# The second FFN's first product by Strassen's seven block products, and the low halves of G made ahead of the first slot

**Trace summary.** The page is one execution under the profiler, slowest core; times in us unless marked ns, Lnnn a source line. Parts: engine busy times, 40 slices in busy tenths (PEclk is TensorE's granted clock), DMA queues, the critical chain, the costliest instruction groups (busy, mean ns, idle before and its releaser), DMA issues.

```text
span 995.8 us, 11169 instructions
## 1 busy us (share of the span) xinstructions
PE 977.7 (98%) x4184; PEld 788.9 (79%) x4184; DVE 579.0 (58%) x951; ACT 425.3 (43%) x722; POOL 357.4 (36%) x328
## 2 busy tenths in 40 slices
PE   7989999999999999999999999999999999999998
PEld 3567888887778888888888888888888888888886
DVE  4678899886488888885343434343343434344333
ACT  4566667765367676665222222222222222222211
POOL 4479799865178787674010011001001100100000
PEclk9999999999999999999999999999999999999999
DMA  8512100100121211101001101010110101001001
GB/s 279 161 48 51 42 1 1 42 1 0 58 73 33 74 32 42 42 1 47 37 1 42 41 1 42 1 42 1 42 41 1 42 1 42 1 1 41 1 1 42
DMA packets 16998, 37.17 MB, mean 37 GB/s; under 512 B 3779, under 2 KB 11203, under 8 KB 16190
## 3 DMA queue, kind: packets, MB, share of 16 engines
q1 hardware_dynamic: 16944, 36.46, 10.9%
HBM read 24.10 MB, written 12.34 MB: 37 GB/s over the span
## 4 chain that ended last, share of the span: by engine, by line
PE 71%; DVE 0%; issue 0%
PE PS L408 24%; PE PS L407 24%; PE PS L409 24%; DVE y L805 0%; DVE a_sb L834 0%
## 5 line engine op out<-in xcount | busy, mean ns | idle before, releaser
L408 PE MATMUL PS<-g_hi,wo_lo 128*128 128x502 f32 x768 | 300.5, 391 | 0.0
L407 PE MATMUL PS<-g_lo,wo_hi 128*128 128x502 f32 x768 | 299.7, 390 | 0.4 <-issue 0.4
L409 PE MATMUL PS<-g_hi,wo_hi 128*128 128x502 f32 x768 | 299.5, 390 | 0.0
L1012 POOL TENSOR_TENSOR g_lo<-h,g_hi 128x502 fp32r<-128x502 f32 x192 | 248.8, 1318 | 106.2 <-ACT g_hi L655 105.5
L667 ACT ACTIVATE h<-PS 128x502 f32<-128x502 f32 x192 | 113.6, 592 | 381.1 <-PE PS L409 381.1
L860 DVE CAST g_hi<-h 128x502 fp32r<-128x502 f32 x192 | 80.6, 420 | 291.0 <-PE PS L409 291.0
L407 PEld LDWEIGHTS PS<-g_lo,wo_hi 128*128 128x128 f32 x768 | 145.0, 189 | 32.3 <-issue 0.8
L408 PEld LDWEIGHTS PS<-g_hi,wo_lo 128*128 128x128 f32 x768 | 145.0, 189 | 30.5
L409 PEld LDWEIGHTS PS<-g_hi,wo_hi 128*128 128x128 f32 x768 | 145.0, 189 | 29.9
L650 ACT ACTIVATE PS<-h,slope 128x502 f32<-128x502 f32 x192 | 123.8, 677 | 80.5 <-DVE h L842 80.5
L847 DVE SCALAR_TENSOR_TENSOR h<-PS,sign,h 128x502 f32<-128x502 f32 x192 | 133.3, 736 | 20.7 <-ACT PS L650 20.7
(11 more groups left out here) (101 smaller groups left out, 878.8 us busy)
## 6 DMA issues: line engine op xcount, KB each, us to landing
x_scratch<-y SPq DMA_DIRECT2D x12, 502.0 KB, 2.6
x_in<-x_scratch SPq DMA_DIRECT2D x6, 1004.0 KB, 4.7
out_dram<-y SPq DMA_DIRECT2D x12, 502.0 KB, 3.1
xin<-xfold_dram SPq DMA_DIRECT2D x4, 1032.0 KB, 8.2
stage<-w_out_dram SPq DMA_DIRECT2D x16, 256.0 KB, 2.7
w_raw<-w_in_dram SPq DMA_DIRECT2D x8, 256.0 KB, 8.9
stage<-w_in_dram SPq DMA_DIRECT2D x8, 256.0 KB, 4.0
xin<-xfold_dram SPq DMA_DIRECT2D x2, 975.6 KB
```

The source lines that it names most:

```text
L407: nc.tensor.matmul(dst, a_hi, b_lo, start=first, stop=False)
L408: nc.tensor.matmul(dst, a_lo, b_hi, start=False, stop=False)
L409: last = nc.tensor.matmul(dst, a_hi, b_hi, start=False, stop=final)
L1012: nc.gpsimd.tensor_tensor(g_lo[:, i, s, :], h[:, i, s, :], g_hi[:, i, s, :].bitcast(F32), ALU.subtract).then_inc(lo1_done, 1)
```

**Starting point.**

| | before |
|---|---|
| median of 3 runs | 996.01 us |
| the profiled execution's own time | 997.61 us |
| its span | 995.8 us |
| TensorE (PE) busy | 977.7 us, 98%, 4184 matmuls |
| VectorE (DVE) busy | 579.0 us, 58% |
| ScalarE (ACT) busy | 425.3 us, 43% |
| GpSimd (POOL) busy | 357.4 us, 36% |

**Computes.**

```python
X = np.fft.fft(np.fft.fft(x, axis=1), axis=2).real      # x: 2 x 3008 x 256, float32
x = X.reshape(6016, 256)
h = x @ w_in                                            # 256 x 2048
x = (np.maximum(h, 0) + alpha * np.minimum(h, 0)) @ w_out     # first FFN, w_out 2048 x 256
h = x @ w_in2                                           # 256 x 2048
return (h * (1 / (1 + np.exp(-h)))) @ w_out2            # second FFN
```

**Change tried.** Two slots of the second FFN make a pair p. Its first product, 2 x 2 blocks of w_in2 by 2 x 2 blocks of the input (depth by side), takes seven block products in place of eight, by Strassen's algorithm in the form with 15 sums: four sums of weight blocks (S1 to S4), four of input blocks (T1 to T4), and seven sums of products, of which two are accumulated in PSUM. Each block product is still three matmuls of halves. The weights' sums are made by GpSimd while w_in2 is split, in chunks 3 and 4 of the first FFN; the inputs' sums by VectorE, one chunk ahead; the sums of products by VectorE, with one product copied out of PSUM by ScalarE. The high half of the hidden layer moves from VectorE to ScalarE, the low half to GpSimd. A slot's second product is cut into shares of six matmuls, in the order in which the blocks get ready. w_out2 is split during chunk 0 of the second FFN, one piece per pair. Apart from that, the low halves of G's pieces 0 to 2 are made by VectorE and that of piece 3 by GpSimd, all ahead of the first slot; before, VectorE made piece 0 and GpSimd the others between the slots of chunk 0. Places in SBUF and the loads follow.

```diff
+        A11, A12, A22, S1, S2, S3, S4 = range(NA)
+        A21 = 3
+        B11, B21, B22, T1, T2, T3, T4 = range(NX)
+
+        BX, BY, BV, BZ = 6, 7, 4, 5
+        PRODUCTS = ((A11, B11, BX, False), (S2, T2, BY, False), (S1, T1, BV, False), (S3, T3, BZ, False),
+                    (A12, B21, BX, True), (S4, B22, BV, True), (A22, T4, BZ, True))
+
+        READY = ((1, 1), (0, 0), (0, 1), (1, 0))
+        SUM_OF = (3, None, 4, 5)
+
+        DIFFS = (T1, T3, T2, T4)
...
+            def product(c, p, n):
+                a, b, to, more = PRODUCTS[n]
+                q = c * NPAIR + p
+                if p == 0:
+                    pe.wait_ge(x3_lo_done, NX * (c + 1))
+
+                if to == BX:
+                    pe.wait_ge(p1_out, q + 1) if more else q and pe.wait_ge(silu_done, 4 * (q - 1) + 2)
+                elif to == BY:
+                    q and pe.wait_ge(sum_done, 5 * (q - 1) + 1)
+                elif to == BV:
+                    pe.wait_ge(sum_done, 5 * q + 2) if more else q and pe.wait_ge(sum_done, 5 * (q - 1) + 4)
+                else:
+                    pe.wait_ge(sum_done, 5 * q + 3) if more else q and pe.wait_ge(sum_done, 5 * (q - 1) + 5)
+                hi, lo, _, _ = x3_of(c)
+                three(PS[:, to, 0:CW], wi2_hi[:, p, a, :], wi2_lo[:, p, a, :], hi[:, b, :], lo[:, b, :],
+                      first=not more, done=prod_done, more=more)
+
+
+            def share(c, p, n, first, final):
+                q = c * NPAIR + p
+                i, s = READY[n]
+                if c == 0 and n == 0:
+                    pe.wait_ge(wo2_lo_done, p + 1)
+                if p == 0 and first:
+                    kind, was = (2, c - 1) if c else (1, NC - 1)
+                    pe.wait_ge(y_act, 2 * y_count(kind, was) + y_step(kind, s))
+                    pe.wait_ge(y_dve, 2 * y_count(kind, was) + y_step(kind, s))
+                pe.wait_ge(lo2_done, 4 * q + n + 1)
+                for t in range(KT):
+                    w = slice((2 * p + i) * D + t * P, (2 * p + i) * D + (t + 1) * P)
+                    last = three(PS[:, 2 * s + t, 0:CW], wo2_hi[:, w], wo2_lo[:, w], g_hi[:, i, s, :], g_lo[:, i, s, :],
+                                 first=first and p == 0, final=final and p == NPAIR - 1)
+                last.then_inc(y2_done, 1)
+
+            def phase2(c):
+                for p in range(NPAIR):
+                    before = (c, p - 1) if p else (c - 1, NPAIR - 1)
+                    if c == 0 and p == 0:
+                        pe.wait_ge(g_done, halves(NC - 1, FT - 2, 1))
+                        product(c, p, 0)
+                        product(c, p, 1)
+                        second_product(NC - 1, FT - 2)
+                        pe.wait_ge(g_done, halves(NC - 1, FT - 1, 1))
+                        product(c, p, 2)
+                        product(c, p, 3)
+                        second_product(NC - 1, FT - 1)
+                        for n in range(4, 7):
+                            product(c, p, n)
+                        continue
+                    for n in range(4):
+                        product(c, p, n)
+                    share(*before, 0, True, False)
+                    share(*before, 1, True, False)
+                    for n in range(4, 7):
+                        product(c, p, n)
+                    share(*before, 2, False, True)
+                    share(*before, 3, False, True)
...
+            def split_wo2_hi(q):
+                n = N_WO1 + NPAIR + q
+                act.wait_ge(stage_moved[n % 4], stage_count(n))
+                if q == 0:
+                    act.wait_ge(ab_done, halves(NC - 1, FT - 1, 1))
+                nc.scalar.activation(wo2_hi[:, q * PIECE:(q + 1) * PIECE], stage[:, n % 4, :], ACT.Copy).then_inc(wo2_hi_done, 1)
...
+                for p in range(NPAIR):
+                    q = c * NPAIR + p
+                    if p == 1:
+                        evacuate(*((2, c - 1) if c else (1, NC - 1)))
+                    act.wait_ge(prod_done, 7 * q + 1)
+                    if q:
+                        act.wait_ge(sum_done, 5 * (q - 1) + 1)
+                    nc.scalar.activation(sums[:, 0, :], PS[:, BX, 0:CW], ACT.Copy).then_inc(p1_out, 1)
+                    for n, (i, s) in enumerate(READY):
+                        if SUM_OF[n]:
+                            act.wait_ge(sum_done, 5 * q + SUM_OF[n])
+                            nc.scalar.activation(h[:, i, s, :], h[:, i, s, :], ACT.Silu).then_inc(silu_done, 1)
+                        else:
+                            act.wait_ge(prod_done, 7 * q + 5)
+                            if q:
+                                act.wait_ge(lo2_done, 4 * (q - 1) + n + 1)
+                            else:
+                                act.wait_ge(lo1_done, halves(NC - 1, FT - 2 + i, s))
+                            nc.scalar.activation(h[:, i, s, :], PS[:, BX, 0:CW], ACT.Silu).then_inc(silu_done, 1)
+
+                        if q:
+                            act.wait_ge(y2_done, 4 * (q - 1) + n + 1)
+                        else:
+                            act.wait_ge(y1_done, halves(NC - 1, FT - 2 + i, 1))
+                        act.wait_ge(silu_done, 4 * q + n + 1)
+                        nc.scalar.activation(g_hi[:, i, s, :], h[:, i, s, :], ACT.Copy).then_inc(hi2_done, 1)
+                    if c == 0:
+                        split_wo2_hi(p)
+                    if c < NC - 1 and 2 <= p < 6:
+                        for n in range(2 * (p - 2), min(2 * (p - 1), NX)):
+                            split_x3_hi(c + 1, n)
...
-            def G_split_lo_first():
+            def G_split_lo(n):
                 for r in range(2):
-                    dve.wait_ge(G_hi_done, r + 1)
-                    nc.vector.tensor_tensor(G_lo[:, r, 0:PIECE], w_raw[:, 0, r, :], G_hi[:, r, 0:PIECE].bitcast(F32),
-                                            ALU.subtract).then_inc(G_lo_first, 1)
+                    dve.wait_ge(G_hi_done, 2 * n + r + 1)
+                    ns = slice(n * PIECE, (n + 1) * PIECE)
+                    nc.vector.tensor_tensor(G_lo[:, r, ns], w_raw[:, n, r, :], G_hi[:, r, ns].bitcast(F32),
+                                            ALU.subtract).then_inc(G_lo_dve, 1)
...
+            def x3_differ(c, n):
+                _, _, raw, b12 = x3_of(c)
+                a, b = {T1: (b12, raw[:, B11, :]), T3: (raw[:, B22, :], b12), T2: (raw[:, B22, :], raw[:, T1, :]),
+                        T4: (raw[:, B21, :], raw[:, T2, :])}[n]
+                dve.wait_ge(x3_in, 48 * (c + 1))
+                if n in (T2, T4):
+                    dve.wait_ge(x3_diff, 4 * c + {T2: DIFFS.index(T1), T4: DIFFS.index(T2)}[n] + 1)
+                nc.vector.tensor_tensor(raw[:, n, :], a, b, ALU.subtract).then_inc(x3_diff, 1)
...
-                for f in range(FT):
-                    i = f % 2
-                    was = slot_before(2, c, f)
-                    dve.wait_ge(y1_done if was[0] == 1 else y2_done, halves(was[1], was[2], 1))
-                    if f == LAG - 1:
-                        evacuate(*before(2, c))
-                    for s in range(2):
-                        dve.wait_ge(silu_done, halves(c, f, s))
-                        nc.vector.tensor_copy(g_hi[:, i, s, :], h[:, i, s, :]).then_inc(hi2_done, 1)
-                        dve.wait_ge(hi2_done, halves(c, f, s))
-                        nc.vector.tensor_tensor(g_lo[:, i, s, :], h[:, i, s, :], g_hi[:, i, s, :].bitcast(F32),
-                                                ALU.subtract).then_inc(lo2_done, 1)
+                p1, u2, u4 = (sums[:, n, :] for n in range(3))
+                for p in range(NPAIR):
+                    q = c * NPAIR + p
+                    if p == 1:
+                        evacuate(*((2, c - 1) if c else (1, NC - 1)))
+
+                    def block_free(n):
+                        i, s = READY[n]
+                        if q:
+                            dve.wait_ge(lo2_done, 4 * (q - 1) + n + 1)
+                        else:
+                            dve.wait_ge(lo1_done, halves(NC - 1, FT - 2 + i, s))
+
+                    dve.wait_ge(p1_out, q + 1)
+                    dve.wait_ge(prod_done, 7 * q + 2)
+                    nc.vector.tensor_tensor(u2, p1, PS[:, BY, 0:CW], ALU.add).then_inc(sum_done, 1)
+                    dve.wait_ge(sum_done, 5 * q + 1)
+                    dve.wait_ge(prod_done, 7 * q + 3)
+                    nc.vector.tensor_tensor(u4, u2, PS[:, BV, 0:CW], ALU.add).then_inc(sum_done, 1)
+                    dve.wait_ge(sum_done, 5 * q + 2)
+                    dve.wait_ge(prod_done, 7 * q + 4)
+                    block_free(0)
+                    nc.vector.tensor_tensor(h[:, 1, 1, :], u4, PS[:, BZ, 0:CW], ALU.add).then_inc(sum_done, 1)
+                    if c < NC - 1 and p in (2, 3):
+                        x3_differ(c + 1, DIFFS[2 * (p - 2)])
+                        x3_differ(c + 1, DIFFS[2 * (p - 2) + 1])
```

(225 more changed lines are left out.)

194 lines of the change are left out of this document (111 added, 83 removed).

**Estimate beforehand.** The prediction took TensorE to bound the kernel wherever the change acts. From 996.0 us it subtracted 32.8 for fewer matmuls and 5.5 for G's low halves, then added 10 for w_out2's split: 968 us, range 960 to 977.

**Effect.** Change in run time: -3.2%.

| | before | after |
|---|---|---|
| median | 996.18 us (995.71 to 996.72, 4 runs) | 963.69 us (962.91 to 965.77, 4 runs) |
| ratio | 1 | 0.9676, 95% interval 0.966 to 0.9691 |
| span of the profiled execution | 995.8 us | 961.6 us |
| TensorE matmuls | 4184 | 4040 |
| GpSimd busy | 357.4 us | 640.2 us |

The kernel became 32.5 us faster. The profiled executions lie 34.2 us apart, because the one of before took 997.61 us, 1.4 us above its median. The matmuls' lines have new numbers: L454 to L456 are the three of `three` (L407 to L409 before), L1180 is GpSimd's low half of w_out2, L1228 that of the hidden layer. Per pair VectorE makes five sums of products (40 of its 46 operations in a chunk), and three of the seven products, not two (A12 B21, S4 B22 and A22 T4, those with True), are accumulated in PSUM.

A forecast was written before the change was run, and what follows sets the result against it.

The forecast's parts named there:

- 144 matmuls at 0.228 us, 32.8 us: Second FFN: three of 48 matmuls fewer in each of 48 pairs of slots, taking 32.8 us off the path.
- The extra work: Second FFN: new sums on VectorE and one more ScalarE copy per pair cause no expected wait in chunks 1 to 5.
- The strongest way to slower: Second FFN: longer chain about 1 us late in 40 more pairs, giving 1008 us; slower by over 0.2% had chance 0.04.
- G's low halves early, 5.5 us: Early in the kernel: three waits, 4.8 us, and about 1.8 us of reduced clock removed; of 6.6 us, 5.5 counted.
- the 4.8 us in which VectorE stood idle: Before VectorE's first split: an idle time of 4.8 us into which making G's low halves early would fit.
- A loss of 10 us in the second FFN's first chunk: Second FFN's first chunk: splitting w_out2 after each pair's last low half costs 9 us, plus 1 us for the clock.
- forecast 3 with the backlog: First pair of the second FFN's first chunk: 3 us lost, with evacuation and backlog on top of the chain.
- forecast 0.9: Seven pairs with w_out2's split: 0.9 us lost in each, a chain of about 3.6 us against 2.7 us of cover.
- forecast 1: Second FFN's first chunk: 1 us allowed for a clock that may fall.

**Why the prediction was right.**

The main cause: TensorE has no gap in the steady chunks of the second FFN, so their time is their number of matmuls, and the seven-product form takes 24 of 384 from each chunk. Such a chunk fell from 87.7 to 82.0 us in the mean. With three matmuls per pair, whose results nothing reads, put back into the changed kernel, its 963.69 us became 997.5 us: 33.8 us back, where 32.8 was expected. Beside it the early low halves of G gave 6.7 us, and w_out2's split took 10.5 us back.

The forecast was 968 us with a range of 960 to 977; 963.69 us was measured. Its terms one by one:

- "144 matmuls at 0.228 us, 32.8 us", for three fewer in each of 48 pairs: held. TensorE's busy share of 100% from 600 to 990 us in the kernel before was the row that allowed this. The extra work (a chunk's GpSimd time from 5 to 48 us, ScalarE's from 22 to 48 us) stayed hidden in chunks 1 to 5 of the second FFN, as forecast: TensorE has one wait there, of 0.6 us, the last of those for w_out2. The strongest way to slower, a chain of sums, Silu and halves that comes 1 us late in every pair, did not show in them.
- "G's low halves early, 5.5 us": right in kind, a little low. This part alone on the kernel before gave 989.65 against 996.34 us, 6.7 us: three waits of 4.8 us and the clock of 0.91 over 20 us, 1.8 us, sum to 6.6, and within the interval (4.4 to 7.7) all of it came, where I had taken off 1.1 for caution. That the work would fit into the 4.8 us in which VectorE stood idle was nearly wrong. The six low halves took 5.09 us and the split of the transform's columns behind them 1.74 us in place of 0.68, while GpSimd made its low halves of G; the split still ended at 37.7 us, before its 38.2 of the kernel before.
- "A loss of 10 us in the second FFN's first chunk", since w_out2 is now split there, a piece behind each pair's last low half: held nearly to the number. The trace shows eight waits for w_out2's low halves, 6.7 us (2.5 in the first pair, forecast 3 with the backlog; 0.6 in each of the others, forecast 0.9), and 3.4 us at half clock behind the first, where matmuls are 0.42 us apart and not 0.228: eight of them, about 1.5 us (forecast 1). By the lengths of chunks the loss is 91.51 - 81.87 = 9.6 us and 0.86 us more in the second (82.96 us in place of the 82.10 of its like), where the last pair's wait falls: 10.5 us. It is more than 6.7 + 1.5, mainly because the listed idle time understates a short wait: a pair with one lasts 11.11 us in place of 10.25, so it costs 0.86 us, and the forecast's 0.9 was right. With the split of w_out2 moved ahead of a pair's last two low halves the kernel took 954.75 us: 8.9 us of it came back with no operation removed.
- Not counted: 1.1 us at the start of the first FFN's chunk 3, where ScalarE had stood 3.0 us before a load of w_in2 that the change orders earlier (read from the traces; no run changes this alone). This, 1.2 us more from G's low halves and 0.2 us more in each of six chunks of the second FFN make 3.5 us; the loss, 0.5 us larger than counted, takes 0.5 back. Of the 4.3 us by which the time came out below the point 1.3 us stay open, and no run settles them.

How the chain was priced is worth a look. A block's way from its product to its share is long (two sums, Silu, copy, low half), but shares trail the products by one pair, 10 us, so in the steady chunks the length cost nothing. Only the link put last, w_out2's low half, ran late: from a pair's last share it is ready 3.3 us on, and the share that needs it stands right behind the next four products (12 x 0.228 = 2.7 us).

**What to carry to other kernels.**

Where an engine is busy in all of a stretch, price a change there by its instructions times their distance, and then look for the few places where a new hand-over has less cover than its chain is long. A side job in an engine that is half idle can still cost its whole length if it stands last before the instruction that the bound engine waits for: put ahead of the last two low halves instead of behind them, the same 1.3 us per pair gave back 8.9 us. And a wait costs more than its length where the clock falls behind it: 1.5 us more behind the one of 2.5 us.

**What the runs showed of the hardware.**

**The clock behind a wait.** TensorE's granted clock fell to half in one stretch of some 3.4 us behind its longest wait inside the FFNs: behind 3.3 us in the kernel before, 2.5 us in the changed one, and 1.9 us in the one with extra matmuls. The rows of the kernel before, then the wait and the rows of the one with extra matmuls:

```profile
60.70:64.00 3.30, 3.30 (x9) 2.60 (x8) 2.95 (x5) 1.29 (x2) 2.17 (x2) 0.50 0.03 4
```

```profile
PE PS L454 <- POOL wo_lo L1189: 5.8, 8, 1.9
```

```profile
466.00:469.40 3.40, 3.40 (x10) 2.71 (x9) 0.16 (x1) 1.24 (x2) 1.28 (x1) 0.50 0.45 135
440.00:466.00 26.00, 24.14 (x107) 19.66 (x106) 14.51 (x22) 15.03 (x25) 16.19 (x14) 1.00 0.20 72
```

Behind the waits of 0.6 us, seven in a row, and behind the one of 1.3 us in the kernel with the split moved, it stayed at 1.00. At 0.50 (1.2 of 2.4 GHz) matmuls of 502 columns start 0.42 us apart, at 1.00 0.228 us. The Trainium skill (TensorE: Matmul & The Clock Gate, section "Back-to-back issue gap") gives, for matmuls by themselves, one column per cycle at the low clock and 2.5 ns on top at the high one: estimates of 418 and 212 ns. The first agrees with the rows; the second is 16 ns short of them for these float32r matmuls.

**VectorE and GpSimd side by side.** Of one operation, a low half from two operands in SBUF, the changed kernel has these durations on both engines (ns: least, median, most; first and last start; the long ones are near the start); the first is VectorE's split of the transform's columns, the second GpSimd's low half of G:

```profile
L926 DVE TENSOR_TENSOR uv_even<-uv,uv_even x6: 672/746/1743, 35.9 to 282.9; 128x502 fp32r<-128x502 f32 x6
```

```profile
L1187 POOL TENSOR_TENSOR G_lo<-w_raw,G_hi x2: 1710/1716/1723, 35.4 to 37.1; 128x512 fp32r<-128x512 f32 x2
```

While they ran together near 36 us VectorE took 1743 in place of 672 ns, and GpSimd 1716 where its low halves of G took 1297 before. Later, where VectorE began first, only GpSimd got longer: its two low halves took 2.83 us, the next two 2.56 us.

```profile
282.87 0.67 DVE L926 TENSOR_TENSOR uv_even<-uv,uv_even 128x502 fp32r<-128x502 f32 x1
283.10 2.83 POOL L1220 TENSOR_TENSOR g_lo<-h,g_hi 128x502 fp32r<-128x502 f32 x2 [0.34 <-ACT g_hi L773]
...
287.25 2.56 POOL L1220 TENSOR_TENSOR g_lo<-h,g_hi 128x502 fp32r<-128x502 f32 x2 [0.34 <-ACT g_hi L773]
```

In the second FFN, where VectorE's sums have one operand in PSUM, the sums took 678 ns beside GpSimd's low halves. The Trainium skill says so too (SBUF — State Buffer, section "Who interferes with whom"): a VectorE instruction with two SBUF inputs contends with a GpSimd instruction that reads SBUF. It also calls the ports that the two share an exclusive lock, so that the one that comes first holds them and the other waits. The rows at 283 us agree. Those near 36 us do not contradict it, since each of the long instructions (VectorE's at 35.95 us, GpSimd's at 35.4 and 37.1 us) began while one of the other engine was running; no run here changes their order to show it.
